# A delta-rule attention with two expert layers: the first norm, the level masks and the low halves of the dense weights placed elsewhere

**Profile.** One profiled execution on the slowest core, in us unless ns is written; L12 is line 12 of the kernel. 1 busy time (PEld: TensorE's weight loads), 2 busy tenths in 40 slices (PEclk: granted clock), 3 DMA queues, 4 the chain that ended last, 5 costly groups with the idle time before them and its releaser, 6 DMA issues.

```text
span 2228.1 us, 58674 instructions
## 1 busy us (share of the span) xinstructions
PE 2129.0 (96%) x25270; PEld 1608.5 (72%) x25270; DVE 1592.3 (71%) x3313; ACT 1005.0 (45%) x1889; POOL 697.8 (31%) x636
## 2 busy tenths in 40 slices
PE   3689999999999999999999999999999999999999
PEld 3577788787778866677777766667777766667776
DVE  6877777777776457777777777777777777777666
ACT  3565665555556544333333444343334444343333
POOL 5233333323332342243332332232232232223112
PEclk9789999999999999999999999999999999999999
DMA  3211110101100100000000000000000000000000
GB/s 95 84 20 24 24 24 17 20 20 24 24 17 10 58 29 29 1 30 30 1 2 29 29 1 29 29 2 30 29 1 30 29 1 29 30 1 1 30 29 30
DMA packets 92834, 54.21 MB, mean 24 GB/s; under 512 B 75776, under 2 KB 89088, under 8 KB 92192
## 3 DMA queue, kind: packets, MB, share of 16 engines
q1 hardware_dynamic: 89712, 44.14, 7.2%
q10 hardware_dynamic: 2864, 6.30, 0.8%
HBM read 45.72 MB, written 4.72 MB: 23 GB/s over the span
## 4 chain that ended last, share of the span: by engine, by line
PE 86%; DVE 8%; POOL 3%; issue 2%; ACT 2%; DMA 0%; SPq 0%; DVEq 0%; POOLq 0%
PE pC L808 17%; PE pM L798 16%; PE pA L808 8%; PE pP L798 8%; PE pZ L798 8%; PE pM L708 7%; PE pM L722 7%; PE pX L808 4%; PE pP L530 2%; PE pC L502 2%; POOL norm L930 1%; PE pX L553 1%; PE pZ L557 1%; DVE p L1331 1%; DVE IP L1377 1%
## 5 line engine op out<-in xcount | busy, mean ns | idle before, releaser
L1017 POOL TENSOR_TENSOR mid<-s,mid 128x1024 f16<-128x1024 f32 x144 | 306.5, 2129 | 975.7 <-ACT mid L1240 975.6
L808 PE MATMUL pC<-wop,mid 128*128 128x192 f16 x4608 | 396.5, 246 | 0.0
L798 PE MATMUL pM<-x,wop 128*128 128x512 f16 x1728 | 388.6, 379 | 0.0
L808 PEld LDWEIGHTS pC<-wop,mid 128*128 128x128 f16 x4608 | 381.8, 98 | 0.0
L798 PEld LDWEIGHTS pM<-x,wop 128*128 128x128 f16 x1728 | 169.0, 98 | 203.9
L1229 ACT ACTIVATE h<-pP 128x512 f32<-128x512 f32 x96 | 57.3, 597 | 513.4 <-PE pP L798 513.4
L1240 ACT ACTIVATE mid<-s 128x1024 f16<-128x1024 f32 x192 | 203.0, 1057 | 141.3 <-DVE s L1627 139.5
L951 POOL TENSOR_TENSOR mid<-g,mid 128x256 f16<-128x256 f32 x192 | 141.5, 740 | 263.5 <-ACT mid L1127 261.9
L708 PE MATMUL pM<-x,mid 128*128 128x256 f16 x1728 | 209.7, 274 | 13.9 <-DVE g L1436 11.6
L722 PE MATMUL pM<-mid 128*128 128x256 f16 x1728 | 208.3, 278 | 0.0
L808 PE MATMUL pA<-wop,mid 128*128 128x192 f16 x2304 | 205.8, 246 | 2.0 <-DVE mid L1605 2.0
(11 more groups left out here) (227 smaller groups left out, 3613.2 us busy)
## 6 DMA issues: line engine op xcount, KB each, us to landing
stage<-in_moe_w SPq DMA_DIRECT2D x15, 1536.0 KB, 6.7
k_in<-in_k SPq DMA_DIRECT2D x24, 192.0 KB, 3.5
x<-in_q SPq DMA_DIRECT2D x24, 192.0 KB, 2.7
v_in<-in_v SPq DMA_DIRECT2D x24, 192.0 KB, 2.7
out<-mid SPq DMA_DIRECT2D x12, 384.0 KB, 2.4
x<-in_moe_w_in ACTq DMA_DIRECT2D x1, 3072.0 KB, 10.8
x<-in_moe_w_out ACTq DMA_DIRECT2D x1, 3072.0 KB, 12.7
wop<-in_moe_w SPq DMA_DIRECT2D x1, 1536.0 KB, 10.3
```

The costliest lines, as they stand in the source:

```text
L798: ins = pe.matmul(dst[:, :], a, b, start=kd == 0 and m_ == 0, stop=kd == KD - 1 and m_ == 2)
L808: ins = pe.matmul(bank_[:, i * DH:(i + 1) * DH], a, b, start=start and i == 0 and j == js[0] and m_ == 0, stop=stop and i == 1 and j == js ...
L1017: nc.gpsimd.tensor_tensor(aop[:, 1, S1:, j, :], s32[:, g % 2, :, :], aop[:, 0, S1:, j, :], ALU.subtract).then_inc(s_s_lo, 1)
```

**Starting point.**

| what | value |
|---|---|
| time, median of 3 (lowest to highest) | 2228.22 us (2227.84 to 2228.54) |
| profiled execution: its own time | 2229.85 us |
| profiled execution: its span | 2228.1 us |
| TensorE busy | 2129.0 us (96%) |
| VectorE busy | 1592.3 us (71%) |
| ScalarE busy | 1005.0 us (45%) |
| GpSimd busy | 697.8 us (31%) |

**Computes.**

```python
k_n = k / (np.linalg.norm(k, axis=-1, keepdims=True) + 1e-06)
for t in range(S):
    y[:, :, t] = q_t @ state
    state = state + b_t * outer(k_t, v_t - state.T @ k_t)   # k_t from k_n
...
h = x @ w_in                       # dense: 3072x384 @ 384x2048
x = (h / (1 + np.exp(-h))) @ w_out # 2048x384
...
for e in range(E):                 # 8 experts, 384 -> 1024 -> 384
    out += P[:, e:e+1] * (np.maximum(x @ w1[e], 0) @ w2[e])
```

**Change tried.** Three things. The first pair of units (unit 0 and unit 1, one load of keys each) is normalised unit by unit, each behind its own load, with the square root on ScalarE; before, both went together with the root as a power on GpSimd. The keys of unit 0 are the first load, and those of unit 1 are issued from ScalarE's queue. The level masks are built as levels 0 and 1 first, then 2 to 5, with a signal after each. The twelve low halves of the dense weights, one instruction each on VectorE (scale, subtract), become two on GpSimd: a scaling in place and a difference. Cut to its core:

```diff
 # GpSimd
-            root(0)
-            block_masks(range(1, LEV))
-            level_masks()
+            for r in HALVES:
+                const(nc.gpsimd.tensor_copy(ident_h[r, :], ident16[r, r]))
+            block_masks(range(1, FIRST_LEVELS + 1))
+            first_mask()
+            level_masks(range(0, FIRST_LEVELS))
+            block_masks(range(FIRST_LEVELS + 1, LEV))
+            level_masks(range(FIRST_LEVELS, LEV))
             first = unit(0)
             beta_k(first)
             low_kb(first)
...
+            def low_weights(i, lev):
+                pool.wait_ge(s_m1_hi, i * LEV + lev + 1)
+                part = weight_part(lev)
+                nc.gpsimd.tensor_scalar(stage_w[:, part], stage_w[:, part], (SWI, SWO)[i], None,
+                                        ALU.mult).then_inc(s_w_scaled, 1)
+                pool.wait_ge(s_w_scaled, i * LEV + lev + 1)
+                nc.gpsimd.tensor_tensor(wf[i][:, 1, part], stage_w[:, part], wf[i][:, 0, part],
+                                        ALU.subtract).then_inc(s_m1_lo, 1)
...
+                    if (n, s) in SPLITS:
+                        low_weights(*SPLITS[n, s])
 # ScalarE
-            act.wait_ge(s_k_loaded[0], 32)
+            u = unit(1)
+            act.dma_start(k_in[:, 0, H:2 * H, 0:D], rows(k, u)).then_inc(k_loaded(u), 16)
+            def first_root(i):
+                act.wait_ge(s_norm_sq, i + 1)
+                cols = slice(i * H, (i + 1) * H)
+                nc.scalar.activation(norm[:, 1, cols], norm[:, 0, cols], ACT.Sqrt).then_inc(s_first_root, 1)
...
             first = unit(0)
+            first_root(0)
+            first_root(1)
             high_k(first)
 # VectorE
-            def low_weights(i, lev):
-                dve.wait_ge(s_m1_hi, i * LEV + lev + 1)
-                part = weight_part(lev)
-                low_part(wf[i][:, 1, part], stage_w[:, part], (SWI, SWO)[i], wf[i][:, 0, part]).then_inc(s_m1_lo, 1)
...
             def masked(u, lev):
+                if u.n == 0 and lev == FIRST_LEVELS:
+                    dve.wait_ge(s_consts, 4)
...
-            squares(0)
-            sum_squares(0)
-            normalise_first()
+            first_squares(0)
+            first_squares(1)
+            betas()
+            normalise_first(0)
+            normalise_first(1)
...
-                    if (n, s) in SPLITS:
-                        low_weights(*SPLITS[n, s])
```

More of the change, by code:

```diff
@@ L192, in deltanet_moe @@
         s_gate_done = sem("gate_done")
+        s_k_first = [sem(f"k_first{i}") for i in range(2)]
         s_k_loaded = [sem(f"k_loaded{i}") for i in range(2)]
@@ L199, in deltanet_moe @@
         s_root = sem("root")
+        s_first_root = sem("first_root")
         s_norm_step = sem("norm_step")
@@ L254, in deltanet_moe @@
         s_m1_lo = sem("m1_lo")
+        s_w_scaled = sem("w_scaled")
         s_l1_done = sem("l1_done")
@@ L349, in x2_part, with rows, k_loaded, scaled_units @@
             return x2[:, part.block, lo, m_, part.cols]
+        def rows(src, u):
+            return src[u.b, :, u.c * C:(u.c + 1) * C, :].rearrange("h s d -> s h d")
+        def k_loaded(u):
+            return s_k_first[u.p] if u.k == 0 else s_k_loaded[u.k % 2]
+        def scaled_units(u):
+            return u.n + 1 if u.k == 0 else u.k + 2
         HALVES = (slice(0, HC), slice(HC, C))
@@ L353, in deltanet_moe @@
         NORM_STEPS = 3
+        FIRST_LEVELS = 2
         GROUPS = (slice(0, H // 2), slice(H // 2, H))
@@ L401, in _ @@
         def _(sp):
-            sp.dma_start(beta_rows[:, :], beta.rearrange("b h s -> (b h) s")).then_inc(s_beta_raw, 16)
-            def rows(src, u):
-                return src[u.b, :, u.c * C:(u.c + 1) * C, :].rearrange("h s d -> s h d")
             def load_k(u):
@@ L411, in load_k @@
                     sp.wait_ge(s_kT_done, 2 * (j - 1))
-                sp.dma_start(k_in[:, j % 2, u.p * H:(u.p + 1) * H, 0:D], rows(k, u)).then_inc(s_k_loaded[j % 2], 16)
+                sp.dma_start(k_in[:, j % 2, u.p * H:(u.p + 1) * H, 0:D], rows(k, u)).then_inc(k_loaded(u), 16)
             def load_q(u):
@@ L424, in _ @@
             load_k(unit(0))
-            load_k(unit(1))
+            sp.dma_start(beta_rows[:, :], beta.rearrange("b h s -> (b h) s")).then_inc(s_beta_raw, 16)
             load_q(unit(0))
@@ L472, in k_columns @@
             def k_columns(x):
-                pe.wait_ge(s_khat, x.n // UB + 1)
+                pe.wait_ge(s_khat, scaled_units(x))
                 if x.n >= 1:
@@ L891, in block_masks, with level_masks, first_mask @@
                                                   pattern=[[w, C // w], [0, w]], channel_multiplier=-1))
-            def level_masks():
+            def level_masks(levels):
+                lev, n_ = slice(levels.start, levels.stop), len(levels)
                 for r in HALVES:
-                    const(nc.gpsimd.tensor_copy(ident_h[r, :], ident16[r, r]))
-                for r in HALVES:
[L899 to L906, removed]
+                    const(nc.gpsimd.tensor_tensor(lmask[r, lev], blocks[r, lev, r],
+                                                  blocks[r, levels.start + 1:levels.stop + 1, r], ALU.subtract))
+                    const(nc.gpsimd.tensor_tensor(lmask[r, lev], lmask[r, lev],
+                                                  lower[r, r].unsqueeze(1).to_broadcast([HC, n_, HC]), ALU.mult))
+                    const(nc.gpsimd.tensor_tensor(lmask[r, lev], lmask[r, lev],
+                                                  ident_h[r, :].unsqueeze(1).to_broadcast([HC, n_, HC]), ALU.add))
+                pool.sem_inc(s_consts, 1)
+            def first_mask():
+                for r in HALVES:
+                    const(nc.gpsimd.tensor_tensor(zmask[r], blocks[r, 0, r], blocks[r, 1, r], ALU.subtract))
+                    const(nc.gpsimd.tensor_tensor(zmask[r], zmask[r], upper[r, r], ALU.mult))
+                    const(nc.gpsimd.tensor_tensor(zmask[r], zmask[r], ident_h[r, :], ALU.add))
             def beta_k(x):
-                pool.wait_ge(s_khat, x.n // UB + 1)
+                pool.wait_ge(s_khat, scaled_units(x))
                 if x.n >= 1:
@@ L928, in root @@
             def root(j):
-                pool.wait_ge(s_norm_sq, j + 1)
+                pool.wait_ge(s_norm_sq, j + 2)
                 nc.gpsimd.tensor_tensor(norm[:, 1, :], norm[:, 0, :], half[:, :], ALU.pow).then_inc(s_root, 1)
             def bound(j):
-                pool.wait_ge(s_root, j + 1)
+                pool.wait_ge(s_root, j)
                 nc.gpsimd.tensor_scalar(norm[:, 2, :], norm[:, 1, :], 1e-18, None, ALU.max).then_inc(s_bound, 1)
@@ L1267, in _, with betas @@
                 nc.vector.memset(t, 0.0)
[L1268 to L1272, removed]
+            def betas():
+                dve.wait_ge(s_beta_ps, 1)
+                nc.vector.tensor_copy(beta_t[:].rearrange("p c n -> p (c n)"), pM[0][:, 0:NC * B * H]
+                                      ).then_inc(s_beta_ok, 1)
+                dve.wait_ge(s_beta_ok, 1)
+                nc.vector.tensor_scalar(beta_s[:], beta_t[:], SA, None, ALU.mult).then_inc(s_beta_ok, 1)
             def squares(j):
-                dve.wait_ge(s_k_loaded[j % 2], 32 * (j // 2 + 1))
+                dve.wait_ge(s_k_loaded[j % 2], 32 * ((j + 1) // 2))
                 nc.vector.tensor_tensor(ksq[:, :, :], k_in[:, j % 2, :, 0:D], k_in[:, j % 2, :, 0:D],
@@ L1279, in sum_squares @@
             def sum_squares(j):
-                dve.wait_ge(s_squares, j + 1)
+                dve.wait_ge(s_squares, j + 2)
                 if j >= 2:
-                    dve.wait_ge(s_inverse, j - 1)
+                    dve.wait_ge(s_inverse, j)
                 nc.vector.tensor_reduce(norm[:, 0, :], ksq[:, :, :], AX.X, ALU.add).then_inc(s_norm_sq, 1)
@@ L1296, in inverse_norm, with first_squares, normalise_first @@
                 nc.vector.reciprocal(norm[:, 7, :], norm[:, 6, :]).then_inc(s_inverse, 1)
-                dve.wait_ge(s_inverse, j)
+                dve.wait_ge(s_inverse, j + 2)
                 scale_k(j)
-            def normalise_first():
-                n = [0]
+            def first_squares(i):
+                dve.wait_ge(s_k_first[i], 16)
+                rows_ = slice(i * H, (i + 1) * H)
+                nc.vector.tensor_tensor(ksq[:, rows_, :], k_in[:, 0, rows_, 0:D], k_in[:, 0, rows_, 0:D],
+                                        ALU.mult).then_inc(s_squares, 1)
+                dve.wait_ge(s_squares, i + 1)
+                nc.vector.tensor_reduce(norm[:, 0, rows_], ksq[:, rows_, :], AX.X, ALU.add).then_inc(s_norm_sq, 1)
+            def normalise_first(i):
+                n = [5 * i]
+                rows_ = slice(i * H, (i + 1) * H)
+                col = [norm[:, m, rows_] for m in range(8)]
                 def link(ins):
@@ L1307, in link @@
                     dve.wait_ge(s_dve_step, n[0])
[L1309 to L1316, removed]
+                dve.wait_ge(s_first_root, i + 1)
```

(9 more changed lines are left out.)

**Effect.** About level: a run takes 0.40% more time than it did.

The changed kernel takes 2237.36 us (median of 6, 2236.15 to 2238.44) beside 2228.64 us of the kernel before (median of 6): 8.72 us more, ratio 1.0040, 95% interval 1.0029 to 1.0051. The profiled executions have spans of 2234.9 and 2228.1 us.

What follows compares the result with a forecast made beforehand. VectorE and waits between engines were taken to bound the kernel up to the dense block, TensorE behind it. Gains of 2 + 6 - 2.3, near 6 us, were taken as 5, giving 2223 us, range 2215 to 2231.

Steps and rivals of the forecast that it cites:

- The sum of the forecast: Up to the dense block: 2 + 6 - 2.3, near 6 us gained, taken as 5.
- 2 us of gain reckoned: At ScalarE's wait before the second weight load: only about 2 us of the earlier gains survive.
- 3.7 us of gain reckoned from the second six: Behind the second load: 6 us gained on VectorE's tight chain, less 2.3 us for the last part.
- About 4 us: At the start: gain booked for the root leaving GpSimd's queue and VectorE's shorter wait for the masks.
- 1.0 to 1.4 us: On GpSimd: estimated scaling time for 1024 columns, from a 0.74 us memset of 768; 3.5 us a part.
- The way to the other side: GpSimd's scaling takes 4.5 us, its queue falls some 17 us behind by the second load; about 2244 us, slower chance 0.12.
- 6 us: Before the dense block: gain from five of the second six low halves leaving VectorE's tight chain.
- 2.3 us for the last part: Right before the dense block's first matmul: the last low half gets 2.3 us longer on GpSimd.

**Why the prediction was wrong.**

The forecast was 5 us faster; the kernel became 8.7 us slower. The main cause: GpSimd's queue is too long where ScalarE waits for it. The first six low halves of the dense weights, moved to GpSimd, end at 62.4 us, and ScalarE, which may only then load the second matrix into the same staging tile, issues that load at 62.46 us instead of 54.89. With these six alone put back on VectorE, it is issued at 51.61 us, the dense layer begins 9.33 us earlier, and the kernel takes 2227.5 us instead of 2237.4. What the wait delays is the attention's next step on ScalarE, which stood idle for 6.29 us before it; the load itself lands 12.3 us after its issue, some 10 us before its data is first used, at 85.19 us. No run issued the load from another queue.

The sum of the forecast meant a dense layer 5.7 us earlier (2 + 6 - 2.3), and it began 8.80 us later. Of these 14.5 us, 9.6 lie before the second load (2 us of gain reckoned, 7.57 us lost) and 4.9 behind it (3.7 us of gain reckoned from the second six, 1.23 us lost).

- **"About 4 us" for the root that leaves GpSimd and the masks in two parts: right.** With only these parts of the change the kernel took 2225.0 us, 3.9 us less than before. The reason it gave for not counting the whole 5.40 us wait holds too: VectorE's instruction on the diagonal blocks, which had waited for the masks, started 6.9 us earlier, but soon after VectorE waited 3.34 us for ScalarE, which was waiting for the scaled keys that GpSimd makes after the last masks. In the changed kernel these 3.9 us are gone before ScalarE's wait begins: VectorE waits 8.30 us (0.50 before) for the next pair's root, behind two weight parts on GpSimd, and ScalarE's last doubling step before the load starts at 55.52 us, 1.06 us later than before. The forecast counted that root in GpSimd's queue, but not what waits for it.
- **"1.0 to 1.4 us" for one scaling of 128x1024 on GpSimd: wrong, and this was the step that failed.** In the changed kernel it took 2.88 us on average (2.76 to 3.21), more than the 2.13 us of the difference, which has twice the inputs. The estimate was carried over from a fill of 768 columns, which reads nothing. A part took 5.0 us and not 3.5: six scalings account for 17.2 us where some 7 were reckoned, and the sixth part ended at 62.4 us where 53 was reckoned. The scaling's 10 us more cover the 9.4 us. With the scaling left out and all else of the change kept (the low halves are then not the reference's), the kernel took 2224.9 us: the loss is gone. The Trainium skill, GPSIMD Engine Reference, section "Engine selection", calls one-input work on GpSimd "roughly line-rate"; for this multiplication the trace disagrees, with 2.88 us for 1024 columns of fp32.
- **The way to the other side was named, for the right reason but too far.** The forecast's rival was a scaling of 4.5 us and a kernel of 2244 us, in proportion to a 0.558 us multiplication of 128 columns seen in the trace before. Of the two rows at hand, that one does the same operation on the same type; the fill does not. It deserved more than one chance in eight.
- **"6 us" from VectorE's freed time around the second six, less 2.3 us for the last part: wrong.** Moving only the second six to GpSimd cost 2.5 us of time (2227.5 beside 2225.0). VectorE was rid of four instructions, 5.5 us, between 77 and 102 us, and yet stood at the same place: its instruction on the diagonal blocks ended at 102.2 us with the six on GpSimd and at 102.1 us with them on VectorE. The time went into other VectorE instructions, which take longer while GpSimd runs, and into the waits behind them. With the second six on GpSimd, VectorE's copy of the value tile takes 1.82 us in place of 0.35, and the second low half of the system matrix 2.55 us in place of 0.68.
- **The part left out of the sum: what VectorE pays for GpSimd's work.** The kernel without the scaling shows it most plainly, since there GpSimd's queue is no longer the limit. VectorE was freed of the twelve low halves, 15.3 us, five groups of its other instructions grew by 10.9 us, and the dense layer began 0.44 us later than with all twelve halves on VectorE.

Timeline of the kernel without the scaling, GpSimd and VectorE (start, length, engine, line, instruction):

```profile
36.27 2.61 DVE L1401 TENSOR_TENSOR ad<-ah,ident_h 64x512 f16<-64x512 f16 x2
36.44 2.16 POOL L980 TENSOR_TENSOR mid<-x,mid 128x1024 f16<-128x1024 f32 x1 [0.38 <-ACT mid L1185]
...
39.63 2.12 POOL L980 TENSOR_TENSOR mid<-x,mid 128x1024 f16<-128x1024 f32 x1
40.33 0.69 DVE L1426 TENSOR_TENSOR X<-pP,lmask 128x512 f16<-128x512 f32 x1 [0.73 <-PE pP L539]
...
43.39 2.59 DVE L1321 TENSOR_TENSOR k_in<-k_in,norm 128x768 f32<-128x768 f32 x1
...
88.98 0.96 DVE L1321 TENSOR_TENSOR k_in<-k_in,norm 128x768 f32<-128x768 f32 x1
88.98 2.94 POOL L980 TENSOR_TENSOR mid<-x,mid 128x1024 f16<-128x1024 f32 x1 [0.48 <-ACT mid L1185]
89.86 2.61 DVE L1412 TENSOR_TENSOR pl<-p,ph 128x512 f16<-128x512 f32 x1
```

The pair on the diagonal blocks (0.82 us for two elsewhere) ends 0.28 us after GpSimd's difference ends at 38.60. The scaling of the keys that starts at 43.39 us, during a difference that ends at 45.17, needs 2.59 us; the same instruction at 88.98 us, started together with GpSimd's, needs its usual 0.96, and then GpSimd needs 2.94 in place of 2.12. VectorE's next one, at 89.86, is held until GpSimd is done at 91.92. The instruction at 40.33 us reads the matmul's result from PSUM and only the mask from SBUF, and keeps its 0.69 us amid a difference. So in these rows those with both inputs in SBUF wait, and whichever instruction came first runs its usual time; at the common start at 88.98 us that was VectorE's. The Trainium skill states this in SBUF — State Buffer, section "SBUF: two separate sides": the pair of ports that VectorE and GpSimd share is "an exclusive lock, not a bandwidth split"; the trace agrees for the difference. Beside GpSimd's scaling it does not: VectorE's key scaling at 47.04 us in the changed kernel took 1.51 us and not 0.96, and ended at 48.55 us, before GpSimd's scaling did at 49.47. There VectorE was slowed and not shut out; why is open.

**What to carry to other kernels.**

Work moved to an idle engine is not free for the engine that it leaves: with only the differences on GpSimd, VectorE got back 15.3 us and paid 10.9 of them as longer instructions, because those with both inputs in SBUF waited while GpSimd's difference ran. Cost a new instruction by a row with the same operation and type, not by one with a similar number of columns: here the first gave 4.5 us and the second 1.0 to 1.4, where 2.88 was measured, so neither was close. Then walk down the whole queue to every instruction elsewhere that waits for something in it (here VectorE's for the next pair's root, and ScalarE's for the sixth part, at 62 us instead of 53). The mean load of that engine over the kernel, 31% before, says nothing on whether its queue is free in the 40 us that count.

**What was not expected of the hardware.**

- A multiplication by a constant in fp32, one input, takes GpSimd 2.77 us for 128x1024 in most cases, longer than a subtraction of two inputs with an fp16 result, 2.13 us.
- ScalarE's square root is cheap here even with its table load. ScalarE's timeline of the changed kernel:

```profile
6.39 1.28 ACT L1073 ACT_TABLE_LOAD   x1 [6.39 <-DMA x<-in_q]
7.69 0.31 ACT L1073 ACTIVATE norm<-norm 128x8 f32<-128x8 f32 x2
```

  The load of 1.28 us and both roots, 0.31 us, take less than the 2.96 us of GpSimd's power for the same sixteen columns. The load is not even an added cost: the kernel before has one too, at 6.99 us, ahead of ScalarE's first instruction, and both kernels have three in all.
- A copy of 128x384 in fp32 on VectorE, one input, was also held by GpSimd's work: 1.82 us in place of 0.35 when it started during a difference, with the second six halves on GpSimd.
